# Odd halves' attention in pairs of steps, with wide scores in four pieces, on one Trainium2 core

**Trace summary.** The page is one execution under the profiler, slowest core; times in us unless marked ns, Lnnn a source line. Parts: engine busy times, 40 slices in busy tenths (PEclk is TensorE's granted clock), DMA queues, the critical chain, the costliest instruction groups (busy, mean ns, idle before and its releaser), DMA issues.

```text
span 680.0 us, 12287 instructions
## 1 busy us (share of the span) xinstructions
PE 667.8 (98%) x4800; PEld 445.7 (66%) x4800; DVE 389.6 (57%) x771; ACT 322.1 (47%) x805; POOL 155.9 (23%) x200
## 2 busy tenths in 40 slices
PE   7998999999999999999999999999999999999998
PEld 7876656676667665676666666676666666566554
DVE  6989986392856476546574819647387224561200
ACT  2457556423662166722665236662267223663340
POOL 7664710061204420027010712005320000000000
PEclk9999999999999999999999999999999999999999
DMA  9997600005300170000800052000000000000000
GB/s 241 305 351 204 182 0 1 1 12 147 117 1 1 63 211 2 1 1 25 249 2 0 13 154 109 1 0 2 36 1 0 1 25 13 0 1 13 24 0 35
DMA packets 36921, 43.35 MB, mean 64 GB/s; under 512 B 2560, under 2 KB 27264, under 8 KB 36608
## 3 DMA queue, kind: packets, MB, share of 16 engines
q1 hardware_dynamic: 36864, 42.57, 21.0%
HBM read 37.84 MB, written 4.72 MB: 63 GB/s over the span
## 4 chain that ended last, share of the span: by engine, by line
PE 94%; DVE 3%; POOL 1%; issue 1%; ACT 0%; DVEq 0%; POOLq 0%
PE bank L1028 82%; PE bank L1032 6%; PE bank L1224 3%; PE bank L1220 3%; DVE idec L730 1%; DVE shared L778 1%; DVE att L818 1%; DVE nmax L764 0%; POOL rk_sb L390 0%; ACT shared L494 0%; DVE dec L722 0%; ACT ktok L563 0%; POOL rk_sb L388 0%; POOL state L362 0%; DVE state L839 0%
## 5 line engine op out<-in xcount | busy, mean ns | idle before, releaser
L1028 PE MATMUL bank<-wv_sb,k_sb 128*128 128x384 f32 x384 | 139.4, 497 | 0.0
L1028 PE MATMUL bank<-xk_sb,wk_sb 128*128 128x384 f32 x384 | 133.8, 494 | 0.0
L1028 PEld LDWEIGHTS bank<-xk_sb,wk_sb 128*128 128x128 f32 x384 | 69.7, 190 | 45.1 <-issue 4.5
L1028 PEld LDWEIGHTS bank<-wv_sb,k_sb 128*128 128x128 f32 x384 | 67.5, 190 | 38.8 <-issue 3.7
L730 DVE RECIPROCAL idec<-dec 112x260 f32<-112x260 f32 x48 | 82.8, 1754 | 0.6
L421 POOL TENSOR_TENSOR state<-state,carry 112x512 f32<-112x512 f32 x20 | 25.9, 1295 | 247.3 <-DVE state L837 130.9
L494 ACT ACTIVATE shared<-bank,nmax 128x128 f32<-128x128 f32 (+5 forms) x96 | 59.8, 629 | 35.8 <-DVE nmax L764 35.5
L1028 PE MATMUL bank<-xT_sb,wqk_sb 128*128 128x384 f32 (+1 forms) x240 | 64.1, 424 | 0.6 <-ACT xT_sb L569 0.6
L751 DVE TENSOR_TENSOR out_sb<-bank,sg_sb 128x384 f32<-128x384 f32 x24 | 13.3, 556 | 87.6 <-PE bank L1028 87.3
L551 ACT ACTIVATE att<-ident,bonus 128x128 f32<-128x128 f32 x192 | 58.1, 391 | 10.3 <-DVE bonus L738 10.3
L764 DVE TENSOR_REDUCE nmax<-bank 128x1 f32<-128x128 f32 (+5 forms) x96 | 55.4, 619 | 10.1 <-PE bank L1028 8.9
(11 more groups left out here) (91 smaller groups left out, 908.8 us busy)
## 6 DMA issues: line engine op xcount, KB each, us to landing
rk_sb<-in_rk SPq DMA_DIRECT2D x24, 384.0 KB, 6.6
v_sb<-in_v SPq DMA_DIRECT2D x24, 256.0 KB, 6.8
w_sb<-in_wT SPq DMA_DIRECT2D x24, 227.5 KB, 4.9
r_sb<-in_rT SPq DMA_DIRECT2D x24, 224.0 KB, 5.0
k_sb<-in_kT SPq DMA_DIRECT2D x24, 224.0 KB, 5.8
out<-out_sb SPq DMA_DIRECT2D x24, 192.0 KB, 1.9
wk_sb<-in_w_k SPq DMA_DIRECT2D x1, 1536.0 KB, 10.4
wv_sb<-in_w_v SPq DMA_DIRECT2D x1, 1536.0 KB, 15.1
```

The costliest lines, as they stand in the source:

```text
L1028: return nc.tensor.matmul(out, lhsT, rhs, start=start, stop=stop)
```

**Timings so far.**

| what | value |
|---|---|
| time, median of three runs | 681.75 us |
| time of the profiled execution, and its span | 681.72 us, 680.0 us |
| TensorE busy | 667.8 us, 98% of the span |
| VectorE, ScalarE busy | 57%, 47% |
| share of TensorE in the chain that ended last | 94% |
| TensorE's granted clock | 9 tenths or more in all 40 slices |
| TensorE's longest waits in all | 4.0 us at the start, 2.0 us in two waits of transposes |
| attention of the odd half h = 3 before its next linear step | 255.36 to 292.53 us |
| one `mix` group alone in it, two groups in a row in an even half, start to next start | 2.04 us, 3.97 us |
| in steps of 640 keys: one mask, two maxima | 0.43 us, 1.56 us |
| in steps of 640 keys: two exponentials with their sums, two scalings | 1.66 us, 1.14 us |
| two `oT_sb` copies, three `probT` copies | 0.56 us, 1.35 us |

**Reference program.**

```python
# layer 2, for each of the 4 experts (width 64)
q, k, v = x @ wq[e], x @ wk[e], x @ wv[e]
scores = scale * (q @ k.transpose(0, 2, 1))        # 768 x 768, causal
scores = np.where(causal, -1000000000.0, scores)
a = np.exp(scores - scores.max(-1, keepdims=True))
a /= a.sum(-1, keepdims=True) + 1e-09
out += mask[..., None] * w[:, :, kk:kk + 1] * (a @ v @ wo[e])
# layer 3
k = np.maximum(xk @ w_k, 0.0)                      # 384 -> 1024
v = k * k @ w_v                                    # 1024 -> 384
out = v / (1.0 + np.exp(-(xr @ w_r)))
```

**Change tried.** Odd halves' attention is put in an order of its own for each engine: scores and outputs go two steps at a time, `mix` groups 0 and 1, 3 and 4, 6 and 7 stand together, and the outputs of steps 4 and 5 both stand after the first linear step. Scores of an odd step get three banks (0 to 2 or 3 to 5) for both experts, with one bank shared; each wide score tile is written in two pieces, in the order second expert 0 to 256, first expert 0 to 512, second expert 256 to w, first expert 512 to w. The last of these waits for the first by a new semaphore. Transposes of a step go to the banks of its scores, and `probT` holds two steps (`shared` grows from 6 to 8 times 768 columns).

```diff
 def pt_bank(h, m, k):
     if h == 0:
         return (7, 5)[k]
+    if odd(h):
+        return 3 * (m % 2) + k
 def probT_block(h, m, j):
-    return (m % 2 * STEPS if paired(h) else 0) + j
+    return (m % 2 * (STEPS if paired(h) else 2 * NC) if h > 0 else 0) + j
 def mix_bank(hh, i):
     if i < FT and hh != LAST:
-        return 6 if i == 1 else 7
+        return (7, 6, 7, 7, 6, 7, 7, 6)[i]
 # scores(h, i, e)
+            base = 3 * (i % 2)
             if qt_of(h, i) < 4:
-                lo = 2 * (i % 2) + e
-                return bank[:, lo, :]
-            return bank[:, 2 * e:2 * e + 2, :].rearrange("p a x -> p (a x)")
+                return bank[:, base + e, :]
+            return bank[:, base:base + 3, :].rearrange("p a x -> p (a x)")[:, e * S:(e + 1) * S]
 # ScalarE, exponentials
-                    act.wait_ge(max_ready, h * TILES + n + 1)
+                    act.wait_ge(max_ready, h * TILES + (n + 1 if w <= 512 else 2 * i + 2))
 # TensorE, score_step
-                elif i >= 1 and (h == 0 or qt >= 4):
+                elif i >= 1 and h == 0:
                     pe.wait_ge(prob_ready, h * TILES + 2 * i)
+                elif i == 1 and odd(h):
+                    pe.wait_ge(r_ready, (h - 1) * HC + 1)
+                elif i >= 2 and odd(h):
+                    pe.wait_ge(pt_ready, parts_until(h, i - 1))
...
-                for lo in range(0, w, 512):
-                    hi = min(w, lo + 512)
-                    for e in range(2):
...
+                pieces = [(1, 0, 256), (0, 0, 512), (1, 256, w), (0, 512, w)] if w > 512 else [(0, 0, w), (1, 0, w)]
+                for e, lo, hi in pieces:
+                    rows = slice(HD * e, HD * e + HD)
+                    if lo == 512:
+                        pe.wait_ge(part_psum, h // 2 * 2 * QM + i - QM + 1)
+                    x = mm(scores(h, i, e)[:, lo:hi], qk_sb[rows, m, q0:w], qk_sb[rows, QM + m, lo:hi],
+                           stop=not masked_by_pe(h, i) or hi != w)
...
+                    if w > 512 and (e, lo) == (1, 0):
+                        x.then_inc(part_psum, 1)
 # TensorE, order of an odd half
-                        for i in range(A_STEPS - 1):
-                            attention_step(h, i, True)
+            def odd_attention(h):
+
+                score_step(h, 0)
+                score_step(h, 1)
+                group(h - 1, 0)
+                group(h - 1, 1)
+                transposes(h, 0)
+                group(h - 1, 2)
+                transposes(h, 1)
+                score_step(h, 2)
+                score_step(h, 3)
+                output(h, 0)
+                output(h, 1)
+                group(h - 1, 3)
+                group(h - 1, 4)
+                transposes(h, 2)
+                group(h - 1, 5)
+                transposes(h, 3)
+                score_step(h, 4)
+                score_step(h, 5)
+                output(h, 2)
+                output(h, 3)
+                group(h - 1, 6)
+                group(h - 1, 7)
+                transposes(h, 4)
+                transposes(h, 5)
 # TensorE, first linear step after it
+                    if odd(h - 1):
+                        pe.wait_ge(pt_ready, parts_until(h - 1, STEPS - 1))
                     linear_scores(n)
...
-                    if s == 0 and not paired(h):
-                        attention_step(h, A_STEPS - 1, False)
+                    if s == 0 and odd(h):
+                        last_outputs(h)          # output(h, 4), output(h, 5)
```

More of the change, by code:

```diff
@@ L66, in parts, with odd @@
     return [(j, min(4, n - j)) for j in range(0, n, 4)]
+def odd(h):
+    return h % 2 == 1
 def pt_bank(h, m, k):
@@ L78, in probT_block @@
 def probT_block(h, m, j):
-    return (m % 2 * STEPS if paired(h) else 0) + j
+    return (m % 2 * (STEPS if paired(h) else 2 * NC) if h > 0 else 0) + j
 def o_cols(h, m):
-    lo = m % 2 * P if paired(h) else 0
+    lo = m % 2 * P if h > 0 else 0
     return slice(lo, lo + P)
@@ L119, in r_bank @@
     return (4, 5, 6)[t]
-def fill_a(i):
-    groups = {0: ((), ()), 1: ((0, 1), ()), 2: ((), (2,)), 3: ((), (3,)), 4: ((), (4,)), 5: ((), (5,)), 6: ((6,), (7,))}[i]
-    return tuple([q for g in place for q in range(KT * g, KT * (g + 1))] for place in groups)
 def fill_b(s, k):
@@ L198, in build @@
         out_sb = sb("out_sb", [P, 2, F])
-        shared = sb("shared", [P, 6 * S])
+        shared = sb("shared", [P, 8 * S])
         prob = shared[:, 0:4 * S].rearrange("p (a x) -> p a x", a=2)
-        probT = shared[:, 4 * S:6 * S]
+        probT = shared[:, 4 * S:8 * S]
         x2 = shared[:, 0:KT * (TOK + 1)].rearrange("p (t x) -> p t x", t=KT)
@@ L227, in build @@
         score_masked = sem("score_masked")
-        prob_scaled = sem("prob_scaled")
+        prob_scaled, part_psum = sem("prob_scaled"), sem("part_psum")
         pt_psum, pt_ready = sem("pt_psum"), sem("pt_ready")
@@ L244, in scores @@
                 return bank[:, 2 + e, 0:w]
+            if not odd(h):
+                return bank[:, 2 * (i % 2) + e, :]
+            base = 3 * (i % 2)
             if qt_of(h, i) < 4:
-                lo = 2 * (i % 2) + e
-                return bank[:, lo, :]
-            return bank[:, 2 * e:2 * e + 2, :].rearrange("p a x -> p (a x)")
+                return bank[:, base + e, :]
+            return bank[:, base:base + 3, :].rearrange("p a x -> p (a x)")[:, e * S:(e + 1) * S]
         def masked_by_pe(h, i):
@@ L260, in diagonal_blocks @@
             lo = qt_of(h, i) * P
-            if lo < 512:
+            if not odd(h):
                 return bank[:, 2 * (i % 2):2 * (i % 2) + 2, lo:lo + P]
-            return bank[:, 1:4:2, lo - 512:lo - 512 + P]
+            base = 3 * (i % 2)
+            return bank[:, base:base + 3, :].rearrange("p a x -> p (a x)").rearrange("p (e y) -> p e y", e=2)[:, :, lo:lo + P]
         def width(h, i):
@@ L500, in transposed @@
                     act.wait_ge(pt_psum, K + 1)
-                    if paired(h) and m >= 2:
+                    if h > 0 and m >= 2:
                         act.wait_ge(oT_psum, h * STEPS + m - 1)
-                    elif not paired(h) and m >= 1:
+                    elif h == 0 and m >= 1:
                         act.wait_ge(oT_psum, h * STEPS + m)
@@ L511, in first_output @@
                 a.copy(oT_sb[:, m % QM, (m // QM) * P:(m // QM + 1) * P], bank[:, 4, 0:P]).then_inc(oT_ready, 1)
[L513 to L528, removed]
             def attention_pair(h, p):
@@ L542, in attention_pair @@
                     square(h - 1, m)
+            def odd_attention(h):
+                exponentials(h, 0)
+                exponentials(h, 1)
+                relu(h - 1, 0)
+                relu(h - 1, 1)
+                transposed(h, 0)
+                square(h - 1, 0)
+                relu(h - 1, 2)
+                transposed(h, 1)
+                square(h - 1, 1)
+                square(h - 1, 2)
+                exponentials(h, 2)
+                exponentials(h, 3)
+                relu(h - 1, 3)
+                relu(h - 1, 4)
+                transposed(h, 2)
+                square(h - 1, 3)
+                relu(h - 1, 5)
+                transposed(h, 3)
+                square(h - 1, 4)
+                square(h - 1, 5)
+                exponentials(h, 4)
+                exponentials(h, 5)
+                relu(h - 1, 6)
+                relu(h - 1, 7)
+                transposed(h, 4)
+                transposed(h, 5)
+                square(h - 1, 6)
+                square(h - 1, 7)
             def diagonal(n, half=None):
@@ L671, in _ @@
                 elif h > 0:
-                    for i in range(A_STEPS - 1):
-                        attention_step(h, i)
+                    odd_attention(h)
                 if h == LAST:
@@ L782, in oT_copy @@
             def oT_copy(h, m):
-                dve.wait_ge(oT_psum, h * STEPS + (m // 2 * 2 + 2 if paired(h) else m + 1))
+                dve.wait_ge(oT_psum, h * STEPS + m // 2 * 2 + 2)
                 d.tensor_copy(oT_sb[:, m % QM, (m // QM) * P:(m // QM + 1) * P],
                               bank[:, 6, o_cols(h, m)]).then_inc(oT_ready, 1)
[L788 to L797, removed]
             def attention_pair(h, p):
@@ L970, in _ @@
                 n0 = HC * (h + 1)
-                if paired(h):
-                    for p in range(HC + 1):
+                if h > 0:
+                    for p in range(HC + 1 if paired(h) else HC):
                         attention_pair(h, p)
[L974 to L978, removed]
                 if h == LAST:
@@ L982, in _ @@
                     linear_step(h + 1, s)
-                    if s == 0 and not paired(h):
-                        attention_step(h, A_STEPS - 1)
+                    if s == 0 and odd(h):
+                        attention_pair(h, HC)
                     if has(h + 2) and s < 2:
@@ L1013, in _ @@
             mix(LAST - 1, MIX_HID + FT - 1)
-            attention_step(LAST, A_STEPS - 1)
+            attention_pair(LAST, HC)
```

(47 more changed lines are left out.)

**Forecast.** TensorE was taken to bound the kernel; fewer stretches would save 1.24 us an odd half, 5.0 us for four, less some 0.8 us for uneven pieces and semaphore, net about 4.2 us: 677.5 us, range 675.8 to 680.5 us.

**After the run.** Run time went down by 0.84%.

| | before | after |
|---|---|---|
| median | 681.68 us (681.27 to 681.83, 4 runs) | 675.88 us (675.75 to 676.00, 4 runs) |
| ratio, 95% interval | | 0.9916 (0.9899 to 0.9933) |
| profiled execution, its span | 681.72 us, 680.0 us | 676.0 us, 674.3 us |
| odd half h = 3, first score to the experts' sum | 255.36 to 322.62: 67.26 us | 253.97 to 319.79: 65.82 us |

A forecast was written before the change was run, and what follows sets the result against it.

The forecast's parts named there:

- TensorE is bound and freed banks remove no wait: In odd halves TensorE is busy 98% of the span with hardly a wait, so freeing score banks earlier removes none.
- A fixed cost each time TensorE passes from one kind of matmul to another: On TensorE: 0.22 us fixed per score pair, about 0.16 us per outputs stretch, 0.11 us for two mix groups apart.
- The sum, 1.24 us saved in an odd half: Joined scores, outputs, mix groups and transposes together save 1.24 us an odd half, 5.0 us for four.
- Scores 0.44: In each odd half, joining two pairs of wide scores saves 0.44 us.
- outputs 0.48: In each odd half, three stretches of outputs instead of six save 0.48 us.
- mix groups 0.22: In each odd half, five stretches of mix groups instead of seven save 0.22 us.
- transposes 0.1: In each odd half, five stretches of transposes instead of six save about 0.1 us.
- The uneven pieces and the semaphore may cost 0.8 us: Uneven score pieces and the new semaphore may cost some 0.05 us in each of 16 wide steps, 0.8 us.
- The new deadlines hold, by 0.6 us: First score of a pair to first scaling: about 7.6 us, against 8.2 us of TensorE work; margin 0.6 us.
- Both experts' pieces one after the other, 695 us: Strongest way to slower: bank sharing stops overlap, over 1.07 us more in 16 wide steps; slower by over 0.2%: 0.07.

**Why the prediction was right, and where its sizes were off.**

**The main cause.** The kernel went from 681.68 to 675.88 us, 5.8 us faster, because TensorE changes less often the part of its array that it uses. Scores use half the rows, outputs half the columns, mix groups and transposes the whole. With scores and outputs two steps at a time, an odd half has 8 such changes of shape fewer (16 to 8 in the stretches that moved), and each of the four odd halves is 1.44 us shorter: 0.18 us a change. Two kinds of runs show the price. Putting only the wide scores and outputs back one at a time, with the new banks and waits kept, brought back 16 of the 32 changes and 2.9 us of the 5.8 (678.79 us), 0.18 us each. And 49 added dummy matmuls with half the rows cost 0.39 us each more than 49 whole ones (two changes each), with half the columns 0.34 us. In the trace the weights of the next matmul are not loaded ahead across such a change. The other 16 changes were not put back by themselves: for them the count and the stretches of the trace speak.

**The outcome and the range.** The forecast was 677.5 us, within 675.8 to 680.5 us. The measured 675.88 lies 0.1 us above the lower end: the direction and the source were right, but that the number fell inside the range is partly luck, as the gain was forecast at 4.2 us and measured at 5.8.

**"TensorE is bound and freed banks remove no wait": right.** It is busy 98% of the span before and after, and its listed waits are the same.

**"A fixed cost each time TensorE passes from one kind of matmul to another": right as a sum, wrong as a rule.** It was read off start-to-start times (0.22 us a stretch of scores, 0.16 us of outputs), which hold. But it is the shape that costs, not the kind of operation. With two mix groups cut up between the parts of transposes, both of the whole array, 24 changes of kind more in all, the time stayed at 675.85 us. Moving a mix group from between transposes to the groups ahead of them left an odd half at 65.84 us against 65.82. The Trainium skill, "TensorEngine Tiling (Array Packing)", section "Key Properties", states that changing the tiling mode drains TensorE; the runs here agree that a change costs time, 0.39 and 0.34 us for two. Whether the drain or the late loading of weights is what costs, no run here separates.

**The sum, 1.24 us saved in an odd half: 1.44 us measured.** Scores 0.44 predicted, 0.41 measured; outputs 0.48 and 0.47; mix groups 0.22 and 0.41; transposes 0.1 and 0.17. The term that was most too small is that of the mix groups, as it counted only groups that were joined. A single group with outputs on one side takes 2.03 to 2.04 us and one between transposes 1.93 us: groups 2 and 5 stand between transposes now, and gained without being joined. The transposes' term had its reason wrong: the two that were joined took 1.31 and 1.41 us apart and 2.71 together, so joining gave 0.01 us, and the gain came from the two that now have mix groups behind them instead of scores (0.97 to 0.88 us, 1.18 to 1.10).

**"The uneven pieces and the semaphore may cost 0.8 us": wrong, no cost shows.** A pair of wide steps of 640 keys takes 2.36 us for 5120 columns, a pair of 256 keys in the even halves 1.07 us for 2048; at 0.42 ns a column both are 0.2 us over their columns. This is the rest of the distance between the 4.2 us forecast and the 5.8 us measured. The order of pieces is where it could have gone wrong: with the first expert's 512 keys ahead of the second's 256 the kernel took 681.05 us, because the last piece then waits for a signal that comes only when the 512 is done.

**"The new deadlines hold, by 0.6 us": right, with 1.0 us to spare where it was counted.** In half 3 VectorE's scaling of step 2, which must be done before TensorE transposes it, ends at 271.33 us (a row of two at 270.20 that takes 1.13 us), and the transposes start at 272.36. The thinner margin is at step 0, which the change left as it was: scaling ends at 259.77 us and the transposes start at 260.35. Joining the masks that TensorE adds to scores 0 and 1 delayed that scaling and used up these 0.6 us, and the kernel got 1.2 us slower instead of faster.

**"Both experts' pieces one after the other, 695 us": did not happen.** A pair of 640-key steps takes 2.36 us, where its columns one after the other would take more than 4. Even with all of the second expert's pieces issued ahead of the first's, the kernel took 676.48 us.

**What to carry to other kernels.**

Where TensorE is bound and shows no waits, look at the shape column of its timeline (`64*128`, `128*64`, `128*128`) and count the changes from one shape to another. Here each cost about 0.2 us, while changes between operations of one shape were free and could be used to fill deadlines. Measure a stretch from its start to the start of the next, for one and for two steps, and the fixed part falls out. Do not go by the number of stops of the weight loads: about half of those that the change removed stood within one shape and cost nothing. Before a producer's work is moved later to save such a change, read from the timeline how long before its use the consumer's operand was ready, and give it other work of the same shape to hide behind.

**What the runs showed of the hardware.**

- A change of shape costs 0.17 to 0.20 us. It was measured between the whole array and half its rows (49 dummies, 98 changes, 19.1 us), the whole and half its columns (98 changes, 16.5 us), and half the rows and half the columns (16 changes, 2.9 us).
- It stops the weight loads, though not every change is counted as a stop: the dummies of half the rows gave 49 more stops on issue, those of half the columns 98. Whole ones gave none.
- A semaphore of a matmul waits for matmuls issued ahead of it, even on the other half of the rows: a 512-key piece issued ahead cost 0.33 us in each of 16 steps, a 256-key piece nothing.
- The two row halves overlap without being issued in turn, and a matmul of one half can start before earlier ones of the other. Issued expert by expert, a pair of 640-key steps took 2.46 us against 2.36, where its columns one after the other would take more than 4 us.
